# Where an attention burst stands at the ends of the two 256-token tiles of a fused linear-attention and two-MLP kernel

## The diff under test

The two bursts at `LOW_AT[5]` and `LOW_AT[9]` stood behind the last slot of tile 0 and of tile 1 (places 35 and 71). Now they stand two slots earlier, behind down 9 (places 33 and 69). The tables computed from them move too: `HIGH_AT[4]` from 32 to 30 and `HIGH_AT[8]` from 68 to 66, and the spots of chunks 4 and 8 are packed into a gap of 6 slots, where it was 8, while those of chunks 5 and 9 have a gap of 12, where it was 10. Nothing of the computation is altered.

```diff
 EARLIEST = (3, 15, 27)
 EVERY = (-1, 9, 18, 27)
+
+AHEAD = 2
+BEFORE_LAST = -3
 LOW_AT = {2 + _j: _s for _j, _s in enumerate(EARLIEST)}
 for _t in range(1, TILES1 - 1):
     for _j, _s in enumerate(EVERY):
-        LOW_AT[FIRST[_t + 1] + 1 + _j] = _t * SLOTS + _s
+        LOW_AT[FIRST[_t + 1] + 1 + _j] = _t * SLOTS + (BEFORE_LAST if _s < 0 and _t <= AHEAD else _s)
 UPPER = 0.65
 HIGH_AT = {_g: LOW_AT[_g] + int((LOW_AT[_g + 1] - LOW_AT[_g]) * UPPER) for _g in range(2, NCH)}
...
 FIRST_SCALE = (1, 1, 2, 2)
-
-AHEAD = 2
```

## What the kernel has to compute

```python
for t in range(S):                                   # B, H, S, D = 4, 8, 768, 48
    cur = np.einsum('bhd,bhe->bhde', u[None] * kt, vt)
    y[:, :, t] = np.einsum('bhd,bhde->bhe', rt, state + cur)
    state = w[None, :, :, None] * state + np.einsum('bhd,bhe->bhde', kt, vt)
...
g = x @ w_gate                                       # x is 3072 x 384, w_gate 384 x 1536
silu = g * (1.0 / (1.0 + np.exp(-g)))
val = x @ w_val
return (silu * val @ w_out).astype(np.float32)       # the second MLP divides x by its rms first
```

## Where the time went without the edit

| | |
|---|---|
| time, median of 3 runs (lowest to highest) | 977.74 us (973.48 to 978.0) |
| time of the profiled execution | 977.77 us |
| its span | 976.0 us |
| TensorE busy with matmuls | 954.7 us, 98% |
| VectorE busy | 666.1 us, 68% |
| GpSimd busy | 549.7 us, 56% |
| ScalarE busy | 404.6 us, 41% |
| share of TensorE in the chain that ended last | 84% |

### Profiler output for the unedited kernel

One profiled execution on the slowest core, in us unless ns is written; L12 is line 12 of the kernel. 1 busy time (PEld: TensorE's weight loads), 2 busy tenths in 40 slices (PEclk: granted clock), 3 DMA queues, 4 the chain that ended last, 5 costly groups with the idle time before them and its releaser, 6 DMA issues.

```text
span 976.0 us, 23912 instructions
## 1 busy us (share of the span) xinstructions
PE 954.7 (98%) x9426; PEld 794.2 (81%) x9426; DVE 666.1 (68%) x1074; ACT 404.6 (41%) x853; POOL 549.7 (56%) x441
## 2 busy tenths in 40 slices
PE   7989999999999999999999999999999999999998
PEld 5979987888888888888887888787888778888887
DVE  4886657566857767684525967788677889577670
ACT  4543334334324433333343545444633436444423
POOL 7598886555666665565232415778526688211134
PEclk6899999999999999999999999999999999999999
DMA  8554433434454442434141536443064441254201
GB/s 301 170 171 126 150 132 117 159 133 167 156 173 136 149 152 101 162 136 141 57 183 20 214 99 230 162 150 119 34 226 153 150 152 64 91 189 162 82 1 65
DMA packets 51359, 135.12 MB, mean 138 GB/s; under 512 B 7408, under 2 KB 10928, under 8 KB 51248
## 3 DMA queue, kind: packets, MB, share of 16 engines
q1 hardware_dynamic: 51248, 133.58, 39.7%
HBM read 107.30 MB, written 25.17 MB: 136 GB/s over the span
## 4 chain that ended last, share of the span: by engine, by line
PE 84%; POOL 8%; issue 5%; DVE 2%; ACT 1%; DMA 0%; SPq 0%; POOLq 0%; DVEq 0%; ACTq 0%
PE ps_down L948 7%; PE ps_down L949 7%; PE ps_down L950 7%; PE ps_val L948 6%; PE ps_val L949 6%; PE ps_val L950 6%; PE ps_gate L948 6%; PE ps_gate L950 6%; PE ps_gate L949 6%; PE ps_level L1057 4%; PE ps_level L1262 3%; PE ps_level L1264 3%; PE ps_level L1263 3%; PE ps_val L1262 1%; PE ps_val L1264 1%
## 5 line engine op out<-in xcount | busy, mean ns | idle before, releaser
L2063 POOL TENSOR_TENSOR h_lo<-h_raw,h_hi 128x512 fp32r<-128x512 f32 (+1 forms) x84 | 111.7, 1330 | 214.6 <-ACT h_hi L1374 205.7
L948 PE MATMUL ps_down<-h_hi,down_hi 128*128 128x512 f32 (+1 forms) x360 | 135.3, 376 | 0.8 <-POOL h_lo L2063 0.8
L949 PE MATMUL ps_down<-h_hi,down_lo 128*128 128x512 f32 (+1 forms) x360 | 132.6, 368 | 0.0
L950 PE MATMUL ps_down<-h_lo,down_hi 128*128 128x512 f32 (+1 forms) x360 | 132.4, 368 | 0.0
L1662 DVE TENSOR_TENSOR h_raw<-h_raw,ps_val 128x512 f32<-128x512 f32 (+1 forms) x84 | 51.0, 608 | 90.0 <-PE ps_val L950 87.2
L1374 ACT ACTIVATE h_hi<-h_raw 128x512 fp32r<-128x512 f32 (+1 forms) x84 | 48.0, 571 | 140.7 <-DVE h_raw L1662 140.7
L948 PE MATMUL ps_gate<-x_hi,up_weights 128*128 128x512 f32 (+1 forms) x252 | 94.0, 373 | 0.0
L948 PE MATMUL ps_val<-x_hi,up_weights 128*128 128x512 f32 (+1 forms) x249 | 90.8, 365 | 1.7 <-ACT y_last L1420 1.7
L950 PE MATMUL ps_gate<-x_lo,up_weights 128*128 128x512 f32 (+1 forms) x252 | 91.2, 362 | 0.0
L949 PE MATMUL ps_gate<-x_hi,up_weights 128*128 128x512 f32 (+1 forms) x252 | 91.0, 361 | 0.0
L949 PE MATMUL ps_val<-x_hi,up_weights 128*128 128x512 f32 (+1 forms) x249 | 90.0, 362 | 0.0
(11 more groups left out here) (296 smaller groups left out, 2378.6 us busy)
## 6 DMA issues: line engine op xcount, KB each, us to landing
ring<-sums_dram SPq DMA_DIRECT2D x72, 640.0 KB, 4.8
r_block<-in_r_blk_dram SPq DMA_DIRECT2D x22, 768.0 KB, 4.6
chunk_in<-in_a_t_dram SPq DMA_DIRECT2D x24, 512.0 KB, 3.5
chunk_in<-in_a_n_dram SPq DMA_DIRECT2D x22, 384.0 KB, 4.3
sums_dram<-sum_lo SPq DMA_DIRECT2D x24, 320.0 KB, 3.0
staging<-in_weights_dram SPq DMA_DIRECT2D x18, 384.0 KB, 3.8
raw<-in_blocks_dram SPq DMA_DIRECT2D x8, 576.0 KB, 5.9
sums_dram<-sum_hi SPq DMA_DIRECT2D x12, 320.0 KB, 2.6
```

The costliest lines, as they stand in the source:

```text
L948: nc.tensor.matmul(dst, w_hi, x_h, start=first, stop=False)
L949: nc.tensor.matmul(dst, w_lo, x_h, start=False, stop=False)
L950: return nc.tensor.matmul(dst, w_hi, x_l, start=False, stop=last)
L2063: nc.gpsimd.tensor_tensor(h_lo[:, f % 3, 0:WIDTH[t]], h_raw[:, f % 2, 0:WIDTH[t]], h_hi[:, f % 3, 0:WIDTH[t]].bitcast(F32), ALU.subtract). ...
```

## Measured

Change in run time: +0.43%.

The changed kernel takes 980.83 us (median of 12 runs, 978.46 to 985.48) where the kernel before took 976.99 us (median of 12, 973.02 to 978.2). The ratio is 1.0043 with a 95% interval of 1.0026 to 1.0059: it is slower by 0.43%, which is 4.2 us of the kernel before; the two medians lie 3.84 us apart.

The account below looks back on a forecast made before the run. TensorE was taken as the bound, busy 954.7 of 976.0 us. Removed waits of -1.7 us and added waits of +1.5 us gave -0.2 us, which no run resolves; predicted 977.3 us, 8 in 10 between 973.6 and 979.8 us.

Parts of the forecast that it names:

- The waits of val block 0 of the next tile for the copy of the result vanish: Ends of tiles 0 and 1: TensorE's two waits for ScalarE's copy out of val's banks vanish, -1.7 us.
- The moved burst waits 0.5 to 1.1 us at each end: Ends of tiles 0 and 1: burst waits for VectorE to take val and GpSimd's k_level, overlapping; +1.5 us in all.
- The 1.95 us gap of TensorE in the burst at the end of tile 1: Burst at the end of tile 1: the 1.95 us gap for issue may move but stays in size.
- The way to the other side: GpSimd and VectorE late: each burst waits 2.5 us or more, down 11 for h_lo; +3.5 us, doubled later, about 981 us.
- the list of what is added: Ends of tiles 0 and 1: burst waits for VectorE and GpSimd as work is packed into six slots, +1.5 us.

## Afterwards

### Why the prediction was wrong

It forecast no change, 977.3 us with a range up to 979.8 us. Measured were 980.83 us, a loss of 0.43%. The main cause was in none of its terms: the move put the place of the attention's burst of matmuls at the end of tile 1 into the same slot of SyncE's program (a slot is one block of a tile, by which every engine's program is laid out) as the first load of the second MLP's weight blocks. The load was issued at 149.09 us instead of 135.70 us, VectorE waited 6.08 us for it at the start of tile 2, TensorE waited 4.01 us for VectorE, and some 3.4 us at half clock followed, worth 1.7 us more (an estimate from the granted clock). Issuing this one load a slot earlier took the changed kernel from 980.8 to 975.6 us; issuing it late in the kernel before, with nothing else altered, took that one to 985.0 us. With the load left in its slot, but ahead of the six small DMAs that move the result, the changed kernel took 975.42 us, so these six and the wait for the copy in front of them made it late.

- *The waits of val block 0 of the next tile for the copy of the result vanish, 1.7 us.* Right: both are gone from the trace.
- *The moved burst waits 0.5 to 1.1 us at each end, for the val block to be taken and for k_level.* Too dear: 1.5 us in all were charged. At the end of tile 1 it waits 0.18 us for VectorE and not at all for GpSimd; at the end of tile 0 both k_level were ready 0.1 us before the burst. What the sum left out is that levels 2 and 3 of chunk 8 (attention matmuls ahead of the burst), which the change pulls forward by two slots as well, wait 0.95 us for VectorE's a_mat.
- *The 1.95 us gap of TensorE in the burst at the end of tile 1, for which no engine is named, stays in size.* Wrong. At the end of tile 1 it vanished with the move, and at the end of tile 0 one of 1.2 us came. With the half clock gone that followed the first, the move itself wins: with the load a slot earlier the changed kernel is 0.21% faster than before (0.9979, 0.9967 to 0.9991), and moving only tile 1's burst, with the load a slot earlier too, wins 0.42% (0.9958, 0.9946 to 0.9969). Moving tile 0's alone wins nothing that can be measured (1.0014, 0.9994 to 1.0033).
- *The way to the other side is GpSimd and VectorE, packed tighter, that are late; about 981 us.* The time was met by luck (980.83 us), and the mechanism was wrong. With the packed gaps kept and only the load moved the loss is gone.

The step that failed is the list of what is added: it has TensorE's waits for VectorE and GpSimd at the ends of tiles 0 and 1, 1.5 us, and puts what the move does to SyncE's order of loads at nothing, without a reason. In its place the runs showed 4.01 us of waiting at the start of tile 2 and 1.7 us of half clock. (The kernel before loses 1.7 us to half clock too, behind the gaps that the move takes away; so 3.0 us lie between the profiled spans.) The sum took the diff as a change of TensorE's order, with GpSimd and VectorE behind it. The table that the diff edits also lays out SyncE's program, in which the burst's loads and moves are six small DMAs (4.13 us) behind a wait for the burst. Whoever listed what else stands in slots 69 to 71 of SyncE's program would have found the load. In the kernel before 12.8 us lay between its issue and its first use, of which it took 5.9 us to land, so 13 us later was too late.

What stays open is the length of the issue gaps. One of them, at the start of the kernel, moved with the number of instructions ahead; what decides whether one costs 0, 1.2 or 4.5 us was not found. Nor was the cause of the spread of some 5 us between single runs of a kernel. Part of it goes with TensorE's clock: of the 29 runs of the kernel before beside the first experiments, the three with a mean granted clock of 0.984 or 0.985 had a median of 979.2 us, the 13 with 0.986 one of 978.3 us, and the ten with 0.988 one of 977.2 us.

### What to carry to other kernels

When a schedule is laid out by slot numbers, a place that is moved must be looked up in the program of every engine that reads the table, the DMA queue's first: whatever now stands behind it in the same slot inherits its wait. For each load ask how long before its first use it is issued and what in front of it waits or is slow to issue; here a load that was issued 12.8 us before its first use, and landed 6.9 us before it, was put behind a wait and six small DMAs and cost 5 us. And a loss in a changed kernel may hide a gain: repair the new wait before the change is thrown away, since here the same move was worth 0.2% once the load was ahead, and 0.4% with the burst of tile 1 alone.

### What the runs showed of the hardware

- Six DMAs of 8 KB each took SyncE 3.7 to 4.7 us to issue, 0.6 to 0.8 us apiece, and the 576 KB load behind them had to wait for that; its own issue took 0.4 to 1.0 us.
- The lower clock followed TensorE's waits around the start of tile 2 whenever they were 3.73, 4.01, 4.78 or 5.45 us in one piece, or 1.95 and 0.85 us with 12 tiny matmuls between. It did not follow one wait of 0.87 us alone, nor two gaps of 1.74 and 1.98 us that stood 3 us apart at the end of tile 0 (granted clock 1.00 from 80 to 100 us). How long it lasted did not follow the wait: by an estimate from the granted clock it was 3.4 us in the kernel before (0.57 over 4 us), and 6.9 us in the same kernel with the load a slot earlier, behind waits of 1.67 and 0.85 us. The rows of the latter are stretch, length, TensorE busy (matmuls), granted clock, DMA share and GB/s:

```profile
146.00:150.00 4.00, 2.36 (x17) 0.64 0.40 120
150.00:154.00 4.00, 4.00 (x11) 0.50 0.35 126
```

- With eight records more at the head of TensorE's program (four matmuls of 8 columns) a 1.95 us gap 140 us later was gone, and another, at the start, stood exactly eight records earlier and was 4.48 us long where it was 2.08 us. The time of the kernel fell by 0.16% (0.9984, 0.9969 to 0.9999), though nothing of its work had changed: a reason to distrust gains of that size.
